# Recurrence of a delta-rule attention block: matmuls interleaved over four quarters of TensorE, and the inverse's last step on GpSimd

**Profile.** The page is one execution under the profiler, slowest core; times in us unless marked ns, Lnnn a source line. Parts: engine busy times, 40 slices in busy tenths (PEclk is TensorE's granted clock), DMA queues, the critical chain, the costliest instruction groups (busy, mean ns, idle before and its releaser), DMA issues.

```text
span 1404.9 us, 34313 instructions
## 1 busy us (share of the span) xinstructions
PE 1344.5 (96%) x12765; PEld 1234.7 (88%) x12766; DVE 1017.4 (72%) x1936; ACT 368.6 (26%) x883; POOL 379.0 (27%) x460
## 2 busy tenths in 40 slices
PE   7889899889999999999999999999999999999996
PEld 7779788888899899987999999999999999999996
DVE  5678787656656666678877777777777777777775
ACT  3557677530111111122121111111121111211110
POOL 1001011115444440575122221213131313131325
PEclk8999999989999999999999999999999999999998
DMA  6655454445333321100000000000000000000003
GB/s 156 134 113 135 107 139 109 121 138 183 111 121 107 108 74 63 41 12 12 23 12 22 11 22 11 23 11 22 11 22 11 22 11 22 11 22 12 11 18 117
DMA packets 101968, 85.55 MB, mean 61 GB/s; under 512 B 57521, under 2 KB 93489, under 8 KB 101873
## 3 DMA queue, kind: packets, MB, share of 16 engines
q1 hardware_dynamic: 78336, 44.62, 12.7%
q10 hardware_dynamic: 20464, 29.89, 6.7%
q0 software_dynamic: 3072, 9.71, 1.9%
HBM read 68.01 MB, written 16.18 MB: 60 GB/s over the span
## 4 chain that ended last, share of the span: by engine, by line
PE 88%; DVE 4%; issue 3%; ACT 2%; POOL 1%; DMA 1%; SPq 0%; ACTq 0%; POOLq 0%; DVEq 0%
PE bank L1022 23%; PE bank L1024 23%; PE bank L1023 23%; PE bank L785 12%; PE bank L1058 2%; PE bank L908 1%; PE bank L911 1%; ACT R L1229 1%; POOL out_dram L779 1%; PE bank L1029 1%; PE bank L919 1%; DVE sums L1909 1%; DVE x_mixed L1896 0%; DMA kt_sb<-in_kt_dram 0%; ACTq L1237 0%
## 5 line engine op out<-in xcount | busy, mean ns | idle before, releaser
L1924 DVE SCALAR_TENSOR_TENSOR y_all<-bank,aux_all,y_all 128x384 f32<-128x384 f32 x360 | 218.0, 616 | 102.4 <-PE bank L1024 100.1
L1464 ACT ACTIVATE gTh<-sums 128x512 fp32r<-128x512 f32 x192 | 110.9, 624 | 614.3 <-PE bank L1024 610.5
L1909 DVE TENSOR_TENSOR sums<-bank,sums 128x512 f32<-128x512 f32 x336 | 223.7, 688 | 59.2 <-PE bank L1024 45.8
L1022 PE MATMUL bank<-v2h,gTh 128*128 128x384 f32 x768 | 257.2, 335 | 1.4 <-DVE y_all L1924 0.7
L1024 PE MATMUL bank<-v2h,gTl 128*128 128x384 f32 x768 | 257.2, 335 | 0.0
L1023 PE MATMUL bank<-v2l,gTh 128*128 128x384 f32 x768 | 256.9, 334 | 0.0
L662 POOL TENSOR_TENSOR w_split_sb<-w_raw,w_split_sb 128x384 fp32r<-128x384 f32 (+1 forms) x98 | 110.3, 1170 | 156.4 <-ACT w_split_sb L1418 142.3
L1022 PEld LDWEIGHTS bank<-v2h,gTh 128*128 128x128 f32 x768 | 144.2, 188 | 3.9 <-DVE y_all L1924 1.0
L1023 PEld LDWEIGHTS bank<-v2l,gTh 128*128 128x128 f32 x768 | 144.2, 188 | 1.8
L1024 PEld LDWEIGHTS bank<-v2h,gTl 128*128 128x128 f32 x768 | 144.1, 188 | 0.0
L1913 DVE SCALAR_TENSOR_TENSOR gTl<-sums,gTh 128x512 fp32r<-128x512 f32 x192 | 139.4, 767 | 4.9 <-ACT gTh L1464 1.6
(11 more groups left out here) (239 smaller groups left out, 2668.0 us busy)
## 6 DMA issues: line engine op xcount, KB each, us to landing
w_raw<-in_moe_w_dram ACTq DMA_DIRECT2D x13, 1536.0 KB, 6.9
xs_in<-x_rows SPq DMA_DIRECT2D x31, 203.0 KB, 2.4
v_raw<-in_moe_w_dram SPq DMA_DIRECT2D x15, 384.0 KB, 3.1
kq_sb<-in_kq_dram SPq DMA_DIRECT2D x28, 192.0 KB, 3.7
vt_sb<-in_vt_dram ACTq DMA_DIRECT2D x20, 192.0 KB
vA_raw<-in_moe_w_dram SPq DMA_DIRECT2D x15, 256.0 KB, 2.6
kq_sb<-in_kq_dram SPq DMA_DIRECT2D x14, 256.0 KB, 6.0
x_rows<-zeros SPq DMA_DIRECT2D x15, 203.0 KB, 4.0
```

What stands on the lines that cost most here:

```text
L1022: pe.matmul(dst, lh, rh, start=first, stop=False)
L1464: act.activation(sum_place(gTh, k), sums[:, SUM_TILE[k]], ACT.Relu).then_inc(g_hi, 1)
L1909: dve.tensor_tensor(out_, x, y, ALU.add).then_inc(sum_ok, 1)
L1924: dve.scalar_tensor_tensor(out=a, in0=src, scalar=share, in1=a, op0=ALU.mult, op1=ALU.add).then_inc(acc_ok, 1)
```

**Timings so far.**

- time, median of 3 (lowest, highest): 1404.79 us (1400.71, 1406.83)
- span of the profiled execution: 1404.9 us
- TensorE matmul busy: 1344.5 us (96%)
- VectorE busy: 1017.4 us (72%)
- ScalarE busy: 368.6 us (26%)
- GpSimd busy: 379.0 us (27%)

**Task.**

```python
def _attn_ref(q, k, v, beta):                     # batch 4, 8 heads, 768 tokens, head_dim 48
    k_n = k / (np.linalg.norm(k, axis=-1, keepdims=True) + 1e-06)
    state = np.zeros((B, H, D, D))
    for t in range(S):
        kt, vt, bt = (k_n[:, :, t], v[:, :, t], beta[:, :, t, None])
        y[:, :, t] = np.einsum('bhd,bhde->bhe', q[:, :, t], state)
        v_old = np.einsum('bhde,bhd->bhe', state, kt)
        state = state + bt[:, :, :, None] * np.einsum('bhd,bhe->bhde', kt, vt - v_old)
    return y
# x = y as 3072 tokens x 384
# _moe_ref: top 1 of 8 experts, relu(x @ w1[e]) @ w2[e], scaled by gate and output gate
# _moe2_ref: all 4 experts, out += p[:, e] * (relu(x @ w1[e]) @ w2[e])
```

**Modification.** Keys and queries are laid with their two halves exchanged, so products that read them use the other two quarters of the array. The products with the state keep it exchanged too (advance writes the other half). Twelve of the products of a chunk are interleaved head by head in six pairs, one product of each pair in either set of quarters. The read-out is split into a part from the state and a part from the deltas. The join of two 8x8 blocks to 16x16 moves from VectorE to GpSimd as eight operations, as does the clearing of Y and of y_all, which ScalarE did. VectorE's substitution moves to the start of the chunk. The orders of all queues are new.

```diff
+            def keys(n, a, which, h):
+                return kq_sb[half_rows(CH - a, key_rows(n)), n % NKQ, which, h]
...
+            def advance_head(c, h):
+                for a in HALVES:
+                    last = mul(small(3 + h // NH, CH - a, h), kt_sb[half_rows(a), c % NKT, D * h:D * h + CH], columns(delta, a, h))
+                return last
...
+            def left16_with_advance0(c):
+                if c + 1 < NC:
+                    left16_ready(c + 1)
+                if c + 1 < NC:
+                    pe.wait_ge(delta_ok, 2 * c + 0 + 1)
+                for i in range(NH):
+                    if c + 1 < NC:
+                        a = left16_heads(i)
+                    if c + 1 < NC:
+                        b = advance_head(c, NH * 0 + i)
...
             for c in range(NC):
-                ahead, onward = c + 3 < NC, c + 1 < NC
+                gram0(c)
+                gram1(c)
+                predict0(c)
+                predict1(c)
+                query0_with_solve0(c)
                 if c >= 1:
-                    predict(c, 0)
-                    predict(c, 1)
...
+                    gates_turned(c - 1)
+                solve1(c)
+                left16_with_advance0(c)
                 if c >= 2:
                     ranks(c - 2, 7, 320)
...
+                right16_with_state0(c)
                 if c >= 1:
                     gates_product(c - 1)
...
+                delta0(c)
+                query1_with_left32(c)
                 if c >= 1:
                     gates_back(c - 1)
...
+                state1_with_right32(c)
+                advance1_with_delta1(c)
```

GpSimd's new work and its order:

```diff
+            def inverse_cleared(c):
+                pool.wait_ge(f_mm, 2 * c + 2)
+                pool.memset(Y[:, c % NY], 0.0).then_inc(y_clear, 1)
+
+            def sums_cleared(c):
+                for t in range(3 * (c - 1), min(3 * c, NT + 1)):
+                    pool.memset(y_all[:, t], 0.0).then_inc(y_zero, 1)
+
+            def joined(n):
...
+                shape, wide, links = [128, HB, HB, HB], HB * HB, 7 * (n - 2)
+                pool.wait_ge(sub_chain, 2 * (HB - 1) * (n + 1) + 6)
+                pool.tensor_tensor(terms[:], T[:, 0:HB, 0:HB].rearrange("p a k -> p k a").unsqueeze(3).to_broadcast(shape),
+                                   G[:, 0:HB, HB:BS].unsqueeze(2).to_broadcast(shape), ALU.mult).then_inc(join_chain, 1)
+                pool.wait_ge(join_chain, links + 1)
+                pool.tensor_tensor(piece[:, 0:4 * wide], piece[:, 0:4 * wide], piece[:, 4 * wide:8 * wide], ALU.add).then_inc(join_chain, 1)
...
-            pool.wait_ge(p_ok, 1)
             for c in range(NC):
+                if c >= 2:
+                    rows_out(c - 2)
+                if c == 0:
+                    pool.wait_ge(p_ok, 1)
                 shares_taken(c)
-                if c >= 2:
-                    pool.wait_ge(read_mm, 2 * c + 1)
-                    rows_out(c - 2)
+                if c >= 1:
+                    sums_cleared(c)
+                if c + 2 < NC:
+                    joined(c + 2)
+                if c + NY < NC:
+                    inverse_cleared(c)
```

VectorE's order in a chunk:

```diff
             for c in range(NC):
-                ahead, onward, deep = c + 3 < NC, c + 1 < NC, c + 2 < NC
+                if c and c + 2 < NC:
+                    for i in range(1, 6):
+                        substitute(c + 2, i)
                 if c >= 1:
                     error_taken(c, 0)
+                if c and c + 2 < NC:
+                    for i in range(6, HB):
+                        substitute(c + 2, i)
+                if c >= 1:
                     error_taken(c, 1)
...
+                if c + 1 < NC:
+                    blocks_turned(c + 1)
+                delta_taken(c, 0)
                 if c >= 2:
                     expert_chosen(c - 2)
-                delta_taken(c, 0)
                 delta_taken(c, 1)
...
                 if c >= 2:
                     position_taken(c - 2, 7, 320)
...
-                    join_left(c + 2)
...
-                    join_right(c + 2)
```

More of the change, by code:

```diff
@@ L373, in fused_kernel, with gram_bank, query_bank @@
         acc_ok = sem("acc_ok")
+        def gram_bank(n, p):
+            return bank[3] if n == 0 and p == 1 else bank[0] if n < 3 else bank[p]
+        def query_bank(n, p):
+            return bank[1] if n < 3 else bank[p]
         def turned_tile(n):
@@ L544, in _ @@
             load_vt(1, 1)
-            for c in range(NC):
+            for c in range(NC - 3):
+                if c and c + 4 < NC:
+                    load_k(c + 4, 0)
+                if c and c + 4 < NC:
+                    load_k(c + 4, 1)
+                blocks_written(c + 3, 0, NU)
+                inverse_written(c + 2)
+                blocks_out(c + 3)
+                if c == 2:
+                    sp.wait_ge(cleared, 2)
+                front_rows(c - 2)
+                if c == 1:
+                    load_padding()
+                blocks_in(c + 2)
+                if c + 4 < NC:
+                    load_q(c + 4, 0)
+                if c + 4 < NC:
+                    load_q(c + 4, 1)
+            for c in range(NC - 3, NC):
                 if c == NC - 1:
@@ L802, in key_rows, with gram_ready, gram_head, query_ready @@
                 return D if n == 0 else CH
-            def gram_bank(n, p):
-                return bank[3] if n == 0 and p == 1 else bank[0]
+            def keys(n, a, which, h):
+                return kq_sb[half_rows(CH - a, key_rows(n)), n % NKQ, which, h]
+            def gram_ready(n, p):
+                pe.wait_ge(k_in[n % NKQ], loads_of(n))
+                if n >= 3:
+                    pe.wait_ge(r_ok, 2 * n)
+                    pe.wait_ge(pt_ok, 2 * n - 1 + p)
+                elif n:
+                    pe.wait_ge(r_ok, 2 * n + p)
+            def gram_head(n, h):
+                for a in HALVES:
+                    k = keys(n, a, 0, h)
+                    last = mul(gram_bank(n, h // NH)[half_rows(a), CH * (h % NH):CH * (h % NH) + CH], k, k)
+                return last
             def gram_product(n, p):
-                pe.wait_ge(k_in[n % NKQ], loads_of(n))
-                if n:
-                    pe.wait_ge(r_ok, 2 * n + p)
+                gram_ready(n, p)
                 for h in heads(p):
-                    for a in HALVES:
-                        k = kq_sb[half_rows(a, key_rows(n)), n % NKQ, 0, h]
-                        last = mul(gram_bank(n, p)[half_rows(a), CH * (h % NH):CH * (h % NH) + CH], k, k)
+                    last = gram_head(n, h)
                 last.then_inc(r_mm, 1)
+            def query_ready(n, p):
+                pe.wait_ge(q_in[n % NKQ], loads_of(n))
+                if n >= 3:
+                    pe.wait_ge(r_ok, 2 * n + p + 1)
+                elif n or p:
+                    pe.wait_ge(pt_ok, 2 * n + p)
+            def query_head(n, h):
+                for a in HALVES:
+                    last = mul(query_bank(n, h // NH)[half_rows(a), CH * (h % NH):CH * (h % NH) + CH], keys(n, a, 0, h), keys(n, a, 1, h))
+                return last
             def query_product(n, p):
-                pe.wait_ge(q_in[n % NKQ], loads_of(n))
-                if n or p:
-                    pe.wait_ge(pt_ok, 2 * n + p)
+                query_ready(n, p)
                 for h in heads(p):
-                    for a in HALVES:
-                        kq_h = kq_sb[half_rows(a, key_rows(n)), n % NKQ, :, h]
-                        last = mul(bank[1][half_rows(a), CH * (h % NH):CH * (h % NH) + CH], kq_h[:, 0], kq_h[:, 1])
+                    last = query_head(n, h)
                 last.then_inc(p_mm, 1)
@@ L835, in level16_left, with left16_heads, right16_heads, left32_heads @@
                     pe.wait_ge(y32_ok, n)
+            def left16_heads(g):
+                for a in HALVES:
+                    last = mul(level_out(a, g), R16[half_rows(a), g], X16[half_rows(a), g])
+                return last
+            def right16_heads(n, g):
+                for a in HALVES:
+                    last = mul(level_out(a, g), Z16[half_rows(a), g], solved16(Y[half_rows(a), n % NY], g))
+                return last
+            def left32_heads(g):
+                for a in HALVES:
+                    last = mul(level_out(a, g), R32[half_rows(a), g], X32[half_rows(a), g])
+                return last
+            def right32_heads(n, g):
+                for a in HALVES:
+                    last = mul(level_out(a, g), Z32[half_rows(a), g], solved32(Y[half_rows(a), n % NY])[:, g])
+                return last
+            def level16_left(n):
+                left16_ready(n)
                 for g in range(NG):
-                    for a in HALVES:
-                        last = mul(level_out(a, g), R16[half_rows(a), g], X16[half_rows(a), g])
+                    last = left16_heads(g)
                 last.then_inc(z16_mm, 1)
@@ L843, in level16_right, with left32_ready, level32_left @@
                 for g in range(NG):
```

(192 more changed lines are left out.)

125 lines of the change are left out of this document (56 added, 69 removed).

**Predicted.** TensorE paces the old chunk (20.6 us); after the change a loop of about 23 us was to. Seven steps losing 2.3 us each and one about 5, some 21, less about 11 gained: net +9, so 1414 us, between 1373 and 1436.

**Effect.** Slower: a run takes 4.4% more time than it did.

The change makes the kernel slower: 1464.7 us (median, 1460.9 to 1466.7) against 1402.8 us of the kernel before, run beside it; ratio 1.0436, 95% interval 1.041 to 1.0462. The profiled execution has a span of 1463.0 us.

The account below looks back on a forecast made before the run.

Parts of the forecast that it names:

- The direction: Whole kernel: slower by over 0.5% at chance 0.45, within 0.5% at 0.22, faster by over 0.5% at 0.33.
- the length of the loop: Full chunks, ranks through scatter, join, DRAM and back to TensorE: about 23 us, 2.5 us longer than the old chunk.
- a gain at the two ends of the recurrence: First two steps and the end of the recurrence: together about 11 us gained.
- Those for GpSimd: GpSimd's share of the loop: two indirect DMAs 2.4 us, clearing and shares 1.5 us, join 6.5 us.
- The trip through DRAM: Inverse out and back: 2.85 us to Y's first load, 4.84 to issue eight, about 2 for the last; 9.7 us.
- TensorE's part: In the loop: transposes, paired product, ranks and positions, about 3.5 us.
- a loss of 21 us: Eight steps held by the loop: seven lose 2.3 us each, the next about 5, some 21 us.
- a chunk of 20.6 us: One of the twelve chunks before the change, between two state updates, nearly all filled by TensorE's matmuls: 20.6 us.
- the 9 of the forecast: Whole kernel: net of the loss in eight steps and the gain at start and end, +9 us.
- The quarters forecast to save 4 to 5 us a chunk: Six interleaved pairs on TensorE: up to 0.95 us saved each, some 4 to 5 us a chunk with imperfect overlap.
- TensorE's work to be 16 us: TensorE's own work in a full chunk, with pairs overlapping in opposite corners of the array: about 16 us.
- The forecast's strongest case for a faster kernel: DRAM round trip 6 us instead of 9.7, loop about 19 us or below, time near 1380 us; no separate chance.

Follow-up runs that it names:

- bare stretch: 512 64x64 matmuls over four quarters and 512 over two, without waits, added after the warm-up to the kernel with query loads first and scatter last; 1470.2 us.
- mended kernel: Changed kernel with query loads first, scatter behind the join, chunk 0's substitution and join earlier, last three chunks' inverses before the read-out wait; 1398.0 us.

**Why the prediction was wrong.**

The prediction was 1414 us with a range up to 1436; the kernel took 1464.7. The direction and the kind of cause were right, the size was not. Two of its terms failed: the length of the loop, and a gain at the two ends of the recurrence.

**The main cause.** After the change a closed ring of waits sets the pace of the full chunks: scatter of a chunk's rows, join of the inverse behind it on GpSimd, the inverse out to DRAM, eight loads back into Y, the query load queued behind those on SyncE, the matmuls that are queued behind the query product, ranks, positions, and the next scatter. One turn is 27.9 us in the trace (27.8 in the mean of six), where a chunk took 21.8 in the mean before. With the scatter put behind the join, and nothing else changed, the kernel took 1415.9 us instead of 1464.7; with the query loads put first, and nothing else, 1430.6 us; with the join back on VectorE, and nothing else, 1429.1 us.

**Loop forecast at 23 us, measured 27.9.** The forecast closed the ring through the landing of Y, the transposes and the level-16 product; its terms add up to 23.6 us. Those for GpSimd held: scatter 2.4 us (measured 2.3), clearing and shares 1.5 (1.3), join 6.5 (5.9). The trip through DRAM was put at 9.7 us; out, eight issues and then the query load took 1.7 + 5.1 + 4.3 = 11.1 us. The largest miss was TensorE's part, with transposes and positions 3.5 us in the forecast, 7.4 us in the trace: the ring enters TensorE's queue at the query product, three steps ahead of the level-16 product, so the paired query and solve (1.97 us), the turning of the gates (1.47 us) and the second solve lie in it too. The first two ran at a granted clock of 0.50, after TensorE had stood for 7.8 us; in a turn of the kernel with the query loads first, mostly at the full clock, they took 1.15 and 1.26 us. The order of SyncE's and TensorE's queues was in the diff and was read for Y alone. For its eight steps the forecast had a loss of 21 us; from chunk 1 to chunk 9 it was 34.6 us. It set its loop against a chunk of 20.6 us, while these chunks took 21.8 in the mean before, which hid part of the miss.

**The first two chunks and the end forecast to gain 11 us; they lost 23.3.** This is the larger part of the miss: 15.5 us up to the first delta of chunk 1, and 7.8 us from chunk 9 to the end of the recurrence. (A loss of 21 less a gain of 11 is 10, not the 9 of the forecast.) In chunk 0 the join waited behind the shares, which VectorE computes last (GpSimd stood for 34.3 us), and the query load of chunk 4 waited behind the join. With the scatter and query reorders, the first delta of chunk 1 moved from 91.8 to 86.2 us; with the substitution and join of chunk 0 brought forward and the last inverses sent earlier as well, it came at 78.1 us and the whole kernel took 1398.0 us. At the end the read-out now closes a chunk, and in the last three chunks the inverse waited for it: the step from chunk 9 to 10 took 26.6 us (19.0 before), 25.5 with the two reorders, and 17.9 with the last inverses sent earlier.

**The quarters forecast to save 4 to 5 us a chunk, and TensorE's work to be 16 us.** The overlap exists, about 1.0 us for two products instead of 1.9. But with the ring cut the chunks still took 20.8 us. TensorE's instructions come in blocks of 256. In a bare stretch without data waits, four quarters used a block in 2.1 us and then stopped for 1.65 to 1.92 us; two quarters took 3.73 us for the same block without a stop. In the kernel with the scatter and query reorders, 25 of the 37 block edges between chunks 1 and 9 were such stops, 31.7 us in all, each ended 1.3 to 1.8 us after a packet of instructions had landed; with its products back in two quarters 4 were, 3.7 us. A chunk has about 1180 instructions in TensorE's queue, 4.6 blocks, so at the bare stretch's 3.7 to 4.0 us a block that is 17 to 18.5 us (an estimate from these numbers), more than the 16 us hoped for. In the kernel a block took 4.5 us in the mean: many packets began later than in the bare stretch, and there were waits for data besides. In the end four quarters were worth 8 us there (1415.2 against 1423.6), and 7 to 9 us with the start and tail mended as well (1398.0 against 1405.4).

**The forecast's strongest case for a faster kernel, a DRAM trip of 6 us instead of 9.7, didn't happen.** Eight issues alone took 5.1 us, about as before (4.84 us), with 1.7 us ahead of them for the way out.

What remains open: why the packet of a block begins 1 us after the block before it and why work resumes only 1.3 us or more after it has landed; whether the traffic of the recurrence is what delays it further (light traffic of 64-byte writes did not, and the one long delay in the bare stretch stood beside a full DMA system); and where the rest of the quarters' saving goes.

**What to carry to other kernels.**

When work moves to another engine's queue, walk round every ring that passes through it, queue by queue, and ask at each what stands in front: here a scatter in front of a join and a query load behind a DMA that waits cost 49 of the 62 us, and a few moved lines, at the start and the tail too, brought the kernel to 1398 us. Each engine's order is fixed, so a ring enters an engine at the earliest instruction that waits, not at the one that needs the data. Go through the first and the last chunks on their own: more than a third of the loss (23.3 of 57.9 us) lay there. And when small matmuls are packed, count instructions as well as array time: with matmul and weight load together, two of three block edges here were waits for instructions.

**What was not expected of the hardware.**

- TensorE's instruction supply bounds small matmuls: 256 instructions in about 3.7 to 4.0 us, with all other engines idle too, while the array took them in 2.1 us when they lay in four quarters.
- The next block's packet began only 1.0 to 1.1 us after the first instruction of the block before, and from its landing to the next instruction were 1.3 to 1.5 us.
- Opposite quarters do overlap: 64 instructions of 64x64 in 1.0 us instead of 1.9.
- GpSimd's join of two 8x8 blocks with broadcast operands took 5.9 us (3.4 on VectorE), and in the mended kernel the move there was worth 19 us (1398.0 against 1417.0).
